# Attention-shaped output tiles, tables kept on chip, and a square moved ahead of a copy

## The diff under test

The output stage's tiles become attention's blocks: 16 tiles are whole blocks of 128 rows, and each of the last two holds the tails of two batches, 64 rows each. The tables of places and gates are then written by VectorE straight from the block columns. Only the tails of the odd batches must go from partitions 0 to 63 to partitions 64 to 127, by one DMA for each table. The DRAM tables, their stores and loads are gone. In attention, ScalarE's square stands ahead of the copy of the second block, where it stood behind it.

```diff
--- before.py
+++ after.py
@@ -68,8 +68,6 @@
     d.cum_dram = nc.dram_tensor("cum_dram", [d.NH, 2, d.S], F32).ap()
     d.x_dram = nc.dram_tensor("x_dram", [d.N, d.DM], F32).ap()
     d.ys_dram = nc.dram_tensor("ys_dram", [d.NT * P, d.DM], F32).ap()
-    d.pos_dram = nc.dram_tensor("pos_dram", [d.N], I32).ap()
-    d.gate_dram = nc.dram_tensor("gate_dram", [d.N], F32).ap()
 
     with ExitStack() as top:
         def keep(name, shape, dt=F32):
@@ -87,7 +85,7 @@
         d.raw_loaded = [sem(f"raw_loaded{q}") for q in range(d.QW)]
         d.pieces_high, d.pieces_split = sem("pieces_high"), sem("pieces_split")
         d.onehot_ready, d.now_ready = sem("onehot_ready"), sem("now_ready")
-        d.x_stored, d.pos_stored, d.rows_loaded = sem("x_stored"), sem("pos_stored"), sem("rows_loaded")
+        d.x_stored, d.tails_moved, d.rows_loaded = sem("x_stored"), sem("tails_moved"), sem("rows_loaded")
 
         d.token_at = keep("token_at", [P, d.NT], U32)
         d.rows = keep("rows", [P, d.DM])
@@ -95,8 +93,8 @@
 
         d.pos = keep("token_pos", [P, d.N // P], U32)
         d.gate = keep("token_gate", [P, d.N // P])
-        d.pos_blocks = keep("pos_blocks", [P, d.NC], U32)
-        d.gate_blocks = keep("gate_blocks", [P, d.NC])
+        d.odd_pos = keep("odd_tails_pos", [TAIL, d.NH // d.HB // 2], U32)
+        d.odd_gate = keep("odd_tails_gate", [TAIL, d.NH // d.HB // 2])
 
         d.wa_h = keep("wa_high", [P, d.KA, d.FC], F32R)
         d.wa_l = keep("wa_low", [P, d.KA, d.FC], F32R)
@@ -592,10 +590,10 @@
                             exponentials(k, p, u + 1)
                         elif not last:
                             exponentials(k + 1, 1 - p, 0)
+                        if u == 1 and squares is not None:
+                            square_of(squares)
                         if u in by_act:
                             copy(k, p, u)
-                        if u == 1 and squares is not None:
-                            square_of(squares)
                         if u == 2 and prepare:
                             split_q(k + 2, p, count + 1)
 
@@ -794,13 +792,12 @@
     return d.wexp_h[:, s, j, at], d.wexp_l[:, s, j, at]
 
 
-def token_runs(d, flat, blocks):
-
-    by_batch = flat.rearrange("(b t) -> b t", t=d.S)
-    blocks = blocks[:, :].rearrange("p (b n) -> p b n", n=d.NB)
-    whole = P * (d.NB - 1)
-    return [(by_batch[:, whole:d.S].rearrange("b p -> p b"), blocks[0:TAIL, :, d.NB - 1])] + [
-        (by_batch[:, i * P:(i + 1) * P].rearrange("b p -> p b"), blocks[:, :, i]) for i in range(d.NB - 1)]
+def by_output_tile(d, blocks, tiles, odd):
+
+    of = blocks.rearrange("p (b n) -> p b n", n=d.NB)
+    whole = d.NH // d.HB * (d.NB - 1)
+    return [(tiles[:, 0:whole].rearrange("p (b n) -> p b n", n=d.NB - 1), of[:, :, 0:d.NB - 1]),
+            (tiles[0:TAIL, whole:], of[0:TAIL, 0::2, d.NB - 1]), (odd[:, :], of[0:TAIL, 1::2, d.NB - 1])]
 
 
 def routing(nc, d, sem):
@@ -834,7 +831,7 @@
         tiles = sb("tiles", [P, E])
         base = sb("base", [P, E])
         pos = sb("pos", [P, NC])
-        pos_u, gate = d.pos_blocks, d.gate_blocks
+        gate = sb("gate", [P, NC])
         passed = sb("passed", [1, NT, E])
         expert_f = sb("expert_f", [1, NT])
         tile_i = sb("tile_i", [P, NC], I32)
@@ -866,13 +863,12 @@
                 for q in range(2):
                     sp.wait_ge(d.pieces_split, q + 1)
                     load_expert(sp, d, 0, 1, q)
-                sp.wait_ge(pos_ready, 1)
-                with nc.allow_non_contiguous_dma(reason="one word a token"):
-                    for to, of in token_runs(d, d.pos_dram, pos_u):
-                        sp.dma_start(to, of.bitcast(I32)).then_inc(d.pos_stored, 16)
-                    sp.wait_ge(gate_ready, 1)
-                    for to, of in token_runs(d, d.gate_dram, gate):
-                        sp.dma_start(to, of).then_inc(d.pos_stored, 16)
+                whole = d.N // P - d.NH // d.HB // 2
+                with nc.allow_non_contiguous_dma(reason="two words a row"):
+                    sp.wait_ge(pos_ready, 3)
+                    sp.dma_start(d.pos[TAIL:P, whole:], d.odd_pos[:, :]).then_inc(d.tails_moved, 16)
+                    sp.wait_ge(gate_ready, 4)
+                    sp.dma_start(d.gate[TAIL:P, whole:], d.odd_gate[:, :]).then_inc(d.tails_moved, 16)
 
             @block.gpsimd
             def _(pool):
@@ -929,8 +925,6 @@
                     "p (n e) -> p n e", e=E)), place[:, :, :], ALU.add))
                 link(nc.vector.tensor_tensor(rank[:, :, :], by_expert(place[:, :, :]), onehot[:, :, :], ALU.mult))
                 link(nc.vector.tensor_reduce(pos[:, :], rank[:, :, :], AX.X, ALU.add))
-                nc.vector.tensor_copy(pos_u[:, :], pos[:, :]).then_inc(pos_ready, 1)
-
                 link(nc.vector.tensor_copy(tile_i[:, :], pos[:, :]))
                 link(nc.vector.tensor_single_scalar(tile_i[:, :], tile_i[:, :], P.bit_length() - 1,
                                                     ALU.logical_shift_right))
@@ -958,6 +952,9 @@
                 link(nc.vector.tensor_scalar(expert_f[:, :], expert_f[:, :], float(E - 1), None, ALU.min))
                 nc.vector.tensor_copy(d.tile_expert[:, :], expert_f[:, :]).then_inc(tables_ready, 1)
 
+                for to, of in by_output_tile(d, pos[:, :], d.pos, d.odd_pos):
+                    nc.vector.tensor_copy(to, of).then_inc(pos_ready, 1)
+
                 dve.wait_ge(norm_done, 1)
                 link(nc.vector.tensor_scalar(norm[:, :], norm[:, :], 1e-6, None, ALU.add))
                 link(nc.vector.reciprocal(norm[:, :], norm[:, :]))
@@ -967,6 +964,9 @@
                 link(nc.vector.tensor_reduce(gate[:, :], expo[:, :, :], AX.X, ALU.add))
                 link(nc.vector.tensor_scalar(gate[:, :], gate[:, :], 1e-9, None, ALU.add))
                 nc.vector.reciprocal(gate[:, :], gate[:, :]).then_inc(gate_ready, 1)
+                dve.wait_ge(gate_ready, 1)
+                for to, of in by_output_tile(d, gate[:, :], d.gate, d.odd_gate):
+                    nc.vector.tensor_copy(to, of).then_inc(gate_ready, 1)
 
                 for q in range(2, d.QW):
                     dve.wait_ge(d.pieces_high, q + 1)
@@ -1026,7 +1026,7 @@
     up_done, relu_done, hT_done = sem("up_done"), sem("relu_done"), sem("hT_done")
     h_hi, h_whole, h_lo = sem("m_h_hi"), sem("m_h_whole"), sem("m_h_lo")
     down_done, y_copied, y_stored = sem("down_done"), sem("y_copied"), sem("y_stored")
-    token_loaded, pool_passed = sem("token_loaded"), sem("m_pool_passed")
+    pool_passed = sem("m_pool_passed")
 
     wa_h, wa_l = (w[:, :, :].rearrange("p f n -> p (f n)") for w in (d.wa_h, d.wa_l))
     QA = d.KA * d.FC // d.PW
@@ -1068,11 +1068,6 @@
                 next_product(0, 1, range(2, d.QW))
                 for signal in d.from_one:
                     sp.sem_inc(signal, 1)
-                sp.wait_ge(d.pos_stored, 32 * d.NB)
-                with nc.allow_non_contiguous_dma(reason="one word a token"):
-                    sp.dma_start(d.pos[:, :].bitcast(I32), d.pos_dram.rearrange("(t p) -> p t", p=P)
-                                 ).then_inc(token_loaded, 16)
-                    sp.dma_start(d.gate[:, :], d.gate_dram.rearrange("(t p) -> p t", p=P)).then_inc(token_loaded, 16)
                 with sp.Fori(1, E) as e:
                     for j in range(2):
                         next_product(e, j)
@@ -1083,7 +1078,6 @@
                 sp.wait_ge(d.pieces_split, 2 * E * d.QW + QA)
                 for i in range(2):
                     load_output_piece(sp, d, i)
-                sp.wait_ge(token_loaded, 32)
 
             @block.vector
             def _(dve):
@@ -1158,7 +1152,7 @@
                 h_low(NT - 2)
                 h_low(NT - 1)
                 pool.wait_ge(y_stored, NT * 16)
-                pool.wait_ge(token_loaded, 32)
+                pool.wait_ge(d.tails_moved, 32)
                 gather_group(nc, d, d.yg, 0)
 
             @block.scalar
@@ -1336,6 +1330,14 @@
         psU = ps("o_psU", [P, 4, 512])
         psD = ps("o_psD", [P, 2, 512])
 
+        def out_runs(n):
+
+            b, i = divmod(n, d.NB - 1)
+            if b < d.NH // d.HB:
+                return [(slice(0, P), b * d.S + i * P)]
+            tail = lambda b: b * d.S + (d.NB - 1) * P
+            return [(slice(0, TAIL), tail(2 * i)), (slice(TAIL, P), tail(2 * i + 1))]
+
         def groups(eng, step):
 
             step(0, 0, False, first=True)
@@ -1380,13 +1382,13 @@
 
                     sp.wait_ge(piece_low, i - 1)
                     load_output_piece(sp, d, i)
-                with sp.Fori(0, N // P // 2) as i:
-                    for p in range(2):
-                        n = i * 2 + p
-                        count(sp, out_copied, n + 1)
-                        sp.dma_start(d.out[ds(n * P, P), :], o[:, p, :]).then_inc(out_stored[p], 16)
+                for n in range(N // P):
+                    count(sp, out_copied, n + 1)
```

(5 more changed lines are left out.)

## The computation

```python
# attention: q, k, v are (4, 8, 576, 64), f is (4, 8, 576)
scores = scale * np.matmul(q, k.transpose(0, 1, 3, 2))
cum = np.cumsum(np.log(np.clip(f, 0.0001, 1.0)), axis=-1)
scores = np.where(causal, -1000000000.0, scores + cum[:, :, :, None] - cum[:, :, None, :])
attn = np.exp(scores - np.max(scores, axis=-1, keepdims=True))
attn = attn / (np.sum(attn, axis=-1, keepdims=True) + 1e-09)
attn_out = np.matmul(attn, v)
x = attn_out.transpose(0, 2, 1, 3).reshape(2304, 512)
# experts: expert_emb (8, 512), w1 (8, 512, 1024), w2 (8, 1024, 512)
xn = x / (np.linalg.norm(x, axis=-1, keepdims=True) + 1e-06)
logits = xn @ en.T / tau            # en: expert_emb, normalised
expert_idx = np.argmax(logits, axis=1)
gate_w = softmax(logits)[np.arange(N), expert_idx]
for e in range(8):
    mask = expert_idx == e
    out[mask] = gate_w[mask, None] * (np.maximum(x[mask] @ w1[e], 0.0) @ w2[e])
# dense layer: w1, w2, w3 (512, 768), w_out (768, 512)
h = np.maximum(np.maximum(out @ w1, out @ w2), out @ w3)
return h @ w_out
```

## Where the time went without the edit

| what | value |
| --- | --- |
| time, median of 3 (lowest to highest) | 984.05 us (983.45 to 985.04) |
| the profiled execution's own time | 978.22 us |
| its span | 976.1 us |
| mean granted TensorE clock | 0.963 |
| TensorE matmul busy | 887.8 us (91%) |
| VectorE, ScalarE, GpSimd busy | 443.9, 373.4, 261.7 us |
| granted clock 115 to 135 us | 0.83 |
| granted clock 332 to 336 us | 0.50 |
| routing's last VectorE split starts at 306.82 (two of them) | 2.29 us |
| DMA packets under 512 bytes, 285 to 345 us | 9635 of 11233 |

### Its profile

How to read it: one execution, slowest core, us unless ns; L and a number is a source line. 1 busy time by engine, 2 the same in 40 slices (tenths; PEclk the granted TensorE clock), 3 DMA queues, 4 the chain that set the end, 5 groups by cost and what they waited for, 6 DMA issues and landing times. The chain is left out here.

```text
span 976.1 us, 17879 instructions
## 1 busy us (share of the span) xinstructions
PE 887.8 (91%) x5202; PEld 781.3 (80%) x5203; DVE 443.9 (45%) x921; ACT 373.4 (38%) x719; POOL 261.7 (27%) x260
## 2 busy tenths in 40 slices
PE   3999999999951699999999999949999999999997
PEld 3888888888840578888888888838999999999996
DVE  5676656666666386537588600003523131313121
ACT  4565656666670233334344444323421222221111
POOL 2222222222222345556565533322010100000000
PEclk9999989999975799999999999988999999999999
DMA  5344444545346866336366611014210200000000
GB/s 143 87 113 117 126 115 119 137 114 153 94 150 47 143 226 213 119 128 214 109 209 208 199 39 43 33 54 130 97 65 1 65 1 33 1 33 1 22 11 32
DMA packets 59343, 96.28 MB, mean 99 GB/s; under 512 B 33128, under 2 KB 33128, under 8 KB 59312
## 3 DMA queue, kind: packets, MB, share of 16 engines
q1 hardware_dynamic: 52272, 78.03, 29.3%
q0 software_dynamic: 3440, 11.27, 4.0%
q10 hardware_dynamic: 3600, 6.56, 1.7%
HBM read 79.69 MB, written 16.16 MB: 98 GB/s over the span
## 5 line engine op out<-in xcount | busy, mean ns | idle before, releaser
L698 PE MATMUL psO<-v_sb,pT 128*128 128x73 f32 (+2 forms) x960 | 124.2, 263 | 0.3
L698 PEld LDWEIGHTS psO<-v_sb,pT 128*128 128x128 f32 (+2 forms) x960 | 107.7, 175 | 13.2 <-issue 6.5
L1142 POOL TENSOR_TENSOR m_h_low<-hT,m_h_high 128x512 fp32r<-128x512 f32 x50 | 78.4, 1589 | 102.8 <-ACT hT L1190 102.8
L788 DVE TENSOR_TENSOR wexp_low<-raw,wexp_high 128x1024 fp32r<-128x1024 f32 x62 | 99.2, 1601 | 2.1
L1492 PE MATMUL o_psU<-x_high,wb_high 128*128 128x384 f32 x288 | 97.5, 339 | 0.0
L1494 PE MATMUL o_psU<-x_high,wb_low 128*128 128x384 f32 x288 | 96.3, 334 | 0.0
L1493 PE MATMUL o_psU<-x_low,wb_high 128*128 128x384 f32 x288 | 96.2, 334 | 0.0
L1094 DVE CAST wexp_high<-raw 128x1024 fp32r<-128x1024 f32 x60 | 57.3, 954 | 85.3 <-PE m_psY L1242 63.4
L568 ACT ACTIVATE prob<-negs,rowmin 128x128 f32<-128x128 f32 (+4 forms) x160 | 91.6, 593 | 9.1 <-DVE rowmin L450 8.3
L450 DVE CUSTOM_DVE_ANT_0 negs<-psS,later 128x128 f32<-128x128 f32 (+4 forms) x160 | 85.6, 540 | 9.4 <-PE psS L664 3.7
L663 PE MATMUL psS<-kh,qs 128*128 128x256 f32 (+2 forms) x192 | 75.9, 399 | 15.1 <-DMA kl<-cum_dram 15.1
(11 more groups left out here) (176 smaller groups left out, 1755.6 us busy)
## 6 DMA issues: line engine op xcount, KB each, us to landing
raw<-in_w SPq DMA_DIRECT2D x64, 512.0 KB, 4.9
qk_raw<-in_qk SPq DMA_DIRECT2D x64, 288.0 KB, 4.0
ys_dram<-y ACTq DMA_DIRECT2D x25, 256.0 KB, 2.0
vT_sb<-in_vT SPq DMA_DIRECT2D x16, 288.0 KB, 2.9
raw<-in_wf SPq DMA_DIRECT2D x6, 768.0 KB, 4.2
out_rows_dram<-out_rows SPq DMA_DIRECT2D x18, 256.0 KB, 2.0
v_sb<-in_v SPq DMA_DIRECT2D x32, 128.0 KB, 2.5
x_dram<-xall SPq DMA_DIRECT2D x16, 256.0 KB, 3.1
```

The lines of the kernel that those rows point to most:

```text
L698: last = nc.tensor.matmul(psO[0:m, p, u * W:(u + 1) * W], pT[u][0:n, j * m:(j + 1) * m], v_sb[0:n, p, j, :], start=(j == 0), stop=(j == u))
L788: eng.tensor_tensor(low, d.raw[:, q, :], high.bitcast(F32), ALU.subtract).then_inc(d.pieces_split, 1)
L1142: nc.gpsimd.tensor_tensor(hl[:, half, :], hT[:, half, :], hh[:, half, :].bitcast(F32), ALU.subtract).then_inc(h_lo, 1)
```

## Expected

TensorE was taken to bound attention once nothing else holds it up, and a barrier and then DMA the path to the experts. Savings of 10 + 5 + 7 + 1 = 23 us led to 960.5 us, between 953 and 968.

## Measured

Faster: a run takes 2.7% less time than it did.

The changed kernel takes 958.18 us (954.13 to 959.62, four runs), the one before 983.75 us; the ratio is 0.9732 with a 95% interval of 0.9698 to 0.9767. That is 25.6 us less. The two profiled executions differ by less, 957.8 against 976.1 us of span, because the profiled one of before took only 978.22 us, less than any other recorded execution of that kernel (the next is 981.14 us).

The account below looks back on a forecast made before the run.

Parts of the forecast that it names:

- 10 us in attention: Attention: square ahead of the copy fits ScalarE's 2.02 us idle time, ending TensorE's 0.53 us waits in about 22 heads.
- 5 us at the barrier: Between attention and experts: without the word-wise stores the barrier opens near 310.5 instead of about 315.4, saving 5 us.
- 7 us at the second tile: Experts: the second tile's 6.96 us wait for gathered rows nearly vanishes, as does the reloading of tables: 7 us.
- 1 us of clock: Experts' second tile: about 1 us regained from the clock that fell to 0.5 in the wait for rows.
- The loads back of the tables: Experts, right behind the second tile's wait: reloading of tables should nearly vanish, counted within the 7 us.
- The barrier behind routing now follows VectorE's last split of weights: End of routing: barrier follows the last VectorE split, at 309.1 pushed about 0.9 by five small copies, so near 310.5.
- The output stage stays as it is: Output stage: no change in time; its few more stores lie beside TensorE's work.
- The rival, low clock coming more often once TensorE has no gaps: Attention: a low-clock stretch (3.4 us lost) comes eight times instead of once, about 987 us; chance of slower 0.02.

## Looking back

### Why the prediction was right, and where a term was off

The prediction was 960.5 us (953 to 968), from 10 us in attention, 5 us at the barrier, 7 us at the second tile and 1 us of clock (984.05 us less these 23 is 961.05; the forecast stands half a microsecond lower). The change brought 25.6 us, 983.75 to 958.18 us. The main cause, with the larger share, is that the 4608 four-byte packets of the table stores no longer stand in the DMA queues ahead of a barrier and a gather of rows: with those stores given back to the changed kernel and read by nobody it took 975.23 us, 17 us more, and with as many stores in rows of 80 bytes it took 957.4 us. The other cause is the square: with it moved alone the kernel before took 974.23 in place of 984.22 us, and with it put back alone the changed kernel took 965.78 us.

- *The square fits into ScalarE's idle time ahead of the copy, worth 10 us: right.* ScalarE had stood idle 2.02 us ahead of the copy and the square takes about 0.8 us. TensorE's busy time between 175 and 195 us went from 18.95 to 19.96 us, and back to 18.95 with the square put back. Its idle time ahead of attention's transposes of `prob` went from 11.2 to 0.2 us in the whole execution; the forecast had counted 22 heads at 0.5 us. Two executions with one stretch of low clock each, that of the kernel before and that of the changed kernel with stores in rows of 80 bytes added, reach attention's last product at 282.44 and 272.44 us: 10.0 us at like clock. By medians the square is worth 10.0 us (984.22 to 974.23) and 7.6 us (965.78 to 958.18); four executions of one kernel spread over 4 to 11 us, so these two values do not differ clearly.
- *The barrier comes 5 us earlier (5 us), the experts' wait for the rows of their second tile vanishes (7 us), and so does the low clock it brought (1 us): right in kind, mis-sized against the measured times.* In the profiled pair it is just that: 5.2 us from attention's last product to the experts' first turn of rows, and 8.4 us from there to the first down product, 13.6 in all where 13 were forecast. Of the 8.4 us, 6.96 are the wait for the second tile's rows and 0.73 one for the third's; the 0.7 left is all that the clock can have given. By the medians the tables are worth 16.0 us (974.23 to 958.18) and 18.4 us (984.22 to 965.78). The 13 was read off one execution that took 978.22 us, 6 us less than the median it was subtracted from, so these terms of the sum were together 3 to 5 us too small. In the kernel before with the square moved alone the same two waits were 15.05 and 10.01 us in place of 12.29 and 6.96, and the two stretches together 66.5 us, 18.5 more than the 48.1 of the changed kernel; with the stores given back and read by nobody they were 67.5. The profile of before, at 61.7, thus held the cheapest of three such passages. That the median execution of that kernel had longer waits is likely by this and not shown: only one execution of it was profiled, and more low clock could make up part of the 6 us.
- *The loads back of the tables were counted as part of the 7 us: no run shows a cost of theirs.* Without any load, the changed kernel with the word-wise stores given back took 30.98 us from the experts' first turn to the first down product, against 28.51 in the kernel before and 30.63 in that kernel with the square moved, both of which load the tables.
- *The barrier behind routing now follows VectorE's last split of weights: right.* The split ends at 304.56 us and VectorE's next work starts at 304.88. The added small copies made VectorE's path from routing's first instruction to that split's end 0.5 us longer (22.1 against 21.6), where 0.9 had been allowed.
- *The output stage stays as it is: right.* From the first down product to the end it is 632.0 before and 632.7 us after.
- *The rival, low clock coming more often once TensorE has no gaps (the waits behind the late exponential), until the time is 987 us: it did not happen.* The profiled execution of the changed kernel did have three stretches of low clock in attention (40 to 60, 140 to 160 and around 240 us) where that of before had one, which took back almost half of attention's 10 us in that pair. But the four profiled executions without gaps had 0, 1, 2 and 3 such stretches and the two with gaps 1 and 1. From this few profiles no tie to the gaps can be read, and the medians show that most of the 10 us stay. The 987 was also too high by its own terms: eight stretches in place of one are seven more, 24 us at 3.4 us each, which gives about 984.

The small packets agree with a rule of the Trainium skill ("DMA: Bandwidth & Descriptors", Rules for kernel authors), that a transfer whose last dimension is not contiguous lowers to one descriptor for each element: with the word-wise stores of 4608 elements given back, the changed kernel moved 28680 packets under 512 bytes in the whole execution, 23912 without.

What is left open is, first, whether the number of the packets or their size of 4 bytes makes the cost, as the stores in rows of 80 bytes changed both. Second, it is open which engine was last at the late barrier of the kernel before: SyncE had issued its last store at 310.03 us and waited 5.2 us for another engine that the profile does not name, and the first turn started at 315.61. With the word-wise stores given back to the changed kernel it was SyncE itself, whose last issue took 5.18 us. Both go with the words: with the stores in rows of 80 bytes the barrier follows SyncE's last issue within 1 us. An instruction fetch or the gather of rows held up behind the words could be behind it, and neither was tried. The trace of the kernel before has one packet of an instruction queue there; it starts after 313.5 us and takes 4.2 us, and so ends only after the barrier has opened, which speaks against the fetch. The gather's last packets move between 313 and 314 us, still ahead of the barrier at 315.4.

### What to carry to other kernels

Look at the packets, not at the bytes: two tables of 9 KB each, stored word by word, cost this kernel about 17 us, because their packets stood ahead of a gather and a barrier on the critical path; a layout in which the consumer's tiles are the producer's blocks does away with them. Where an in-order engine idles ahead of an instruction and TensorE waits for the one behind it, move work that is ready anyway from behind that instruction to in front of it. And before a sum from a profile is taken off a median, compare the profiled execution's own time with that median: a difference of 6 us says that something in it, a wait or a stretch of low clock, is larger on most executions.

### What was not expected of the hardware

- The issue of a DMA can stall behind small packets: one move of 0.5 KB took 0.47 us to issue in the changed kernel and 5.18 us behind the word-wise stores; five stores of words took 5.51 us of issue there and 3.10 in the kernel before, and five of 80-byte rows 2.46 us.
- The granted clock fell to the 1.2 GHz level for about 7 us at a time (0.83 over 20 us) while TensorE was busy 19.9 us of 20 or more, and came back by itself. In the two executions where TensorE had gaps (18.95 us of 20 busy) it fell once, at 126 us in both; in those without gaps at different places. One such stretch costs some 3 us; the executions without gaps had between none and three of them before attention's end, and attention ended at 268.66, 272.44, 274.97 and 277.07 us in that order. The Trainium skill ("TensorE: Matmul & The Clock Gate", What's actually happening) says that the throttled clock is the default and that activity releases it. The rise after the barrier agrees, 0.50 in the 5 us from 305 and 1.00 from 315 us; these stretches do not, as TensorE had been busy 19.9 us of the 20 ahead of each of the three in the changed kernel, and here the measurement decides.
